# Running the second MLP inside the tile loop and writing attention output channel by token

**Profile.** How to read it: one execution, slowest core, us unless ns; L and a number is a source line. 1 busy time by engine, 2 the same in 40 slices (tenths; PEclk the granted TensorE clock), 3 DMA queues, 4 the chain that set the end, 5 groups by cost and what they waited for, 6 DMA issues and landing times.

```text
span 865.6 us, 12982 instructions
## 1 busy us (share of the span) xinstructions
PE 825.0 (95%) x4966; PEld 738.7 (85%) x4966; DVE 431.5 (50%) x775; ACT 246.2 (28%) x465; POOL 194.2 (22%) x205
## 2 busy tenths in 40 slices
PE   7779999999999999899999999999999999999998
PEld 6669879879888888788988888888888888888887
DVE  7986686886787876774324222222221322222222
ACT  2433233333323332434223212222121212222212
POOL 4673453554545444542000000000000000000000
PEclk9999999999999999999999999999999999999999
DMA  8523242342242242233101001010110101001001
GB/s 253 163 65 103 76 116 82 85 124 82 70 139 82 70 139 83 71 113 129 55 1 36 10 28 37 1 37 0 37 36 0 36 0 36 0 0 37 1 1 37
DMA packets 34289, 53.49 MB, mean 62 GB/s; under 512 B 3504, under 2 KB 26160, under 8 KB 34256
## 3 DMA queue, kind: packets, MB, share of 16 engines
q1 hardware_dynamic: 34256, 53.04, 20.4%
HBM read 43.59 MB, written 9.44 MB: 61 GB/s over the span
## 4 chain that ended last, share of the span: by engine, by line
PE 79%; DVE 13%; issue 4%; POOL 2%; ACT 0%; DMA 0%; DVEq 0%; SPq 0%; POOLq 0%
PE out_ps L819 6%; PE out_ps L817 6%; PE gate_ps L818 6%; PE gate_ps L819 6%; PE out_ps L818 6%; PE gate_ps L817 6%; PE val_ps L819 6%; PE val_ps L817 6%; PE val_ps L818 6%; PE mlp_ps L817 3%; PE mlp_ps L818 3%; PE mlp_ps L819 3%; DVE g_sb L688 3%; DVE wq_sb L695 2%; PE y_ps L912 2%
## 5 line engine op out<-in xcount | busy, mean ns | idle before, releaser
L774 DVE TENSOR_TENSOR prod<-gate,val_ps 128x512 f32<-128x512 f32 x71 | 48.8, 688 | 256.6 <-ACT gate L573 256.6
L573 ACT ACTIVATE gate<-gate_ps 128x512 f32<-128x512 f32 x71 | 42.5, 599 | 276.2 <-PE val_ps L819 276.2
L819 PE MATMUL out_ps<-wo_hi,prod_lo 128*128 128x384 f32 x288 | 97.1, 337 | 0.0
L817 PE MATMUL out_ps<-wo_hi,prod_hi 128*128 128x384 f32 x288 | 97.0, 337 | 0.0
L818 PE MATMUL out_ps<-wo_lo,prod_hi 128*128 128x384 f32 x288 | 96.7, 336 | 0.0
L819 PE MATMUL gate_ps<-y_hi,gv_lo 128*128 128x512 f32 (+1 forms) x219 | 86.0, 393 | 0.0
L818 PE MATMUL gate_ps<-y_lo,gv_hi 128*128 128x512 f32 (+1 forms) x219 | 85.8, 392 | 0.0
L817 PE MATMUL val_ps<-y_hi,gv_hi 128*128 128x512 f32 (+1 forms) x219 | 84.7, 387 | 0.0
L817 PE MATMUL gate_ps<-y_hi,gv_hi 128*128 128x512 f32 (+1 forms) x219 | 84.7, 387 | 0.0
L819 PE MATMUL val_ps<-y_hi,gv_lo 128*128 128x512 f32 (+1 forms) x219 | 84.6, 386 | 0.0
L818 PE MATMUL val_ps<-y_lo,gv_hi 128*128 128x512 f32 (+1 forms) x219 | 84.6, 386 | 0.0
(11 more groups left out here) (107 smaller groups left out, 1702.1 us busy)
## 6 DMA issues: line engine op xcount, KB each, us to landing
vrk_sb<-in_vrk SPq DMA_DIRECT2D x24, 576.0 KB, 5.4
rk_sb<-in_rkw SPq DMA_DIRECT2D x48, 192.0 KB, 3.4
wq_sb<-in_rkw SPq DMA_DIRECT2D x48, 96.0 KB, 2.3
gv_raw<-in_w_gate_val SPq DMA_DIRECT2D x24, 192.0 KB, 3.6
y_scratch<-yt_sb SPq DMA_DIRECT2D x36, 128.0 KB, 1.7
y_raw<-y_scratch SPq DMA_DIRECT2D x6, 768.0 KB, 4.4
out<-out_sb SPq DMA_DIRECT2D x5, 768.0 KB, 3.5
wo_raw<-in_w_out SPq DMA_DIRECT2D x1, 2304.0 KB, 8.9
```

The source lines that it names most:

```text
L573: nc.scalar.activation(gate[:, i, :], gate_ps[i][:, :], ACT.Sigmoid).then_inc(gate_ready, 1)
L774: nc.vector.tensor_tensor(prod[:, i, :], gate[:, i, :], val_ps[i][:, :], ALU.mult).then_inc(prod_ready, 1)
L817: nc.tensor.matmul(out_ap, hi, w_hi, start=first, stop=False)
L819: return nc.tensor.matmul(out_ap, lo, w_hi, start=False, stop=last)
```

**Old kernel.**

| | before |
|---|---|
| median time | 869.57 us (868.58 to 869.81, 3 runs) |
| the profiled execution, its time | 867.3 us |
| its span | 865.6 us |
| PE busy | 825.0 us (95%) |
| PEld busy | 738.7 us (85%) |
| DVE busy | 431.5 us (50%) |
| ACT busy | 246.2 us (28%) |
| POOL busy | 194.2 us (22%) |
| mean granted clock of TensorE, share of full speed | 0.982 |
| HBM | 43.59 MB read, 9.44 MB written |

**Reference program.**

```python
for t in range(S):
    cur = np.einsum('bhd,bhe->bhde', u[None] * kt, vt)
    y[:, :, t] = np.einsum('bhd,bhde->bhe', rt, state + cur)
    state = wt[:, :, :, None] * state + np.einsum('bhd,bhe->bhde', kt, vt)
# first MLP, d_ff 1024
h = x @ w_in
e = np.exp(h - np.max(h, axis=-1, keepdims=True))
solu = h * e / (np.sum(e, axis=-1, keepdims=True) + 1e-09)
ln = (solu - mean(solu)) / np.sqrt(var(solu) + 1e-06) * g_ln
x = ln @ w_out
# second MLP, d_ff 1536
out = (sigmoid(x @ w_gate) * (x @ w_val)) @ w_out2
```

**Patch.** The second phase is gone. A first loop of five steps (`LEAD`) runs attention and the first MLP for tiles 0 to 4 and ends with the first MLP's output product of chunk 0 (four tiles, 512 tokens). From then on every step n holds three blocks of the second MLP for the chunk finished last and, while there are tiles, the attention and first MLP work of tile n: 19 steps with both, then five with blocks alone. The scratch tensor in DRAM is gone: the first MLP's output is split from PSUM straight into `y_hi` and `y_lo`. The gate, value and output weights no longer stay in SBUF. Each block loads its 576 KB again into one of two buffers, ScalarE writes the high parts and VectorE the low parts, two blocks ahead (output weights one ahead). The output products have the weights as stationary operand and 512 tokens moving (9 matmuls of 512 columns instead of 12 of 384); the first MLP's output product moves 512 columns instead of 256.

The attention output is made directly as channel by token: `state` and `v` are stationary in slices of 32 channels, and `r` or the scores (128 columns) move, 12 and 16 matmuls a tile, each writing 32 of the 128 PSUM partitions. The transposes of y and the VectorE addition are gone. The bonus is put on the diagonal of the scores: GpSimd writes a diagonal matrix for all heads, and VectorE copies the scores over it under a mask. The hidden values of the first MLP are copied from PSUM to SBUF by ScalarE. The host reorders the rows of `w_in`, pads v, and turns the output back.

```diff
-    y_dram = nc.dram_tensor("y_scratch", [KD, P, TOKENS], fp32).ap()
-        gv_hi = tensor(ctx, "gv_hi", [P, 2 * KD * Q4, DM], fp32r)
-        gv_lo = tensor(ctx, "gv_lo", [P, 2 * KD * Q4, DM], fp32r)
+        gv_hi = tensor(ctx, "gv_hi", [P, 2, GV], fp32r)
+        gv_lo = tensor(ctx, "gv_lo", [P, 2, GV], fp32r)
...
+    LEAD = B + 1
+    PER_STEP = KF2 // B
+    STEPS = LEAD + GROUPS * B
+    BLOCKS = GROUPS * KF2
...
+            w_in_raw = tensor(over, "w_in_raw", [P, KD, FF1])
+            w_mid_raw = tensor(over, "w_mid_raw", [P, KF1, DM])
+        raw = tensor(ctx, "raw", [P, 2, GV + DM])
+        gv_hi = tensor(ctx, "gv_hi", [P, 2, GV], fp32r)
+        wo_hi = tensor(ctx, "wo_hi", [P, 2, DM], fp32r)
+        h_sb = tensor(ctx, "h_sb", [P, FF1])
...
+        gate_ps = bank("gate_ps")
+        val_ps = bank("val_ps")
+        out_ps = [bank(f"out_ps{j}") for j in range(KD)]
+        turn_ps = [bank(f"turn_ps{i}") for i in range(3)]
+
+        def y_bank(n):
+            return out_ps[0] if n < LEAD else turn_ps[0]
+
+        def lnt_bank(m, q):
+            return out_ps[1 + q] if m < LEAD - 1 else turn_ps[1 + q]
+
+        def h_bank(n, q):
+            return (gate_ps, val_ps)[q] if n < LEAD else turn_ps[1 + q]
+
+        def mlp1_bank(c, j):
+            return (turn_ps[2], out_ps[0], out_ps[1])[j] if c == 0 else turn_ps[j]
...
+            def next_raw(i):
+                if i < BLOCKS:
+                    sp.wait_ge(gv_lo_made, i - 1)
+                    sp.wait_ge(wo_lo_made, i - 1)
+                    load_raw(i)
...
+            def bonus_diagonal(m):
+                pool.wait_ge(factors_ready, m + 1)
+                at_least(pool, y_done, m - 1)
+                nc.gpsimd.tensor_tensor(scores_sb[:, m % 2, :, :],
+                                        ident[:, :].unsqueeze(1).to_broadcast([P, HEADS, C]),
+                                        factors[:, :].unsqueeze(2).to_broadcast([P, HEADS, C]),
                                         ALU.mult).then_inc(bonus_ready, 1)
...
+            def keep_scores(n):
+                if n == 0:
+                    dve.wait_ge(ident_made, 4)
+                dve.wait_ge(bonus_ready, n + 1)
+                dve.wait_ge(scores_done, n + 1)
+                mask = before[:, :].bitcast(int32).unsqueeze(1).to_broadcast([P, PAIRS, C])
+                for h in range(2):
+                    kept = scores_sb[:, n % 2, :, :].rearrange("p (a h) t -> p h a t", h=2)[:, h, :, :]
+                    last = nc.vector.copy_predicated(kept, mask, turn_ps[h][:, :].rearrange("p (a t) -> p a t", a=PAIRS))
+                last.then_inc(scores_kept, 1)
...
+            for n in range(LEAD):
+                keep_scores(n)
+                sum_factors(n + 1)
+                decays(n + 1)
+                if n == 0:
                     w_in_lo_part(1)
+                x_lo_part(n)
+                update_state(n)
+                decay_state(n + 1)
+                if n == 0:
+                    w_in_lo_part(2)
+                if n >= 1:
+                    row_max(n - 1)
+                if n == 2:
+                    for k in range(KF1):
+                        w_mid_lo_part(k)
+                if n >= 2:
+                    lnt_lo_part(n - 2, 0)
+                    lnt_lo_part(n - 2, 1)
+                if n >= 1:
+                    softmax_times_h(n - 1)
+                    normalise(n - 1)
+            row_max(LEAD - 1)
+            lnt_lo_part(LEAD - 2, 0)
+            lnt_lo_part(LEAD - 2, 1)
+            softmax_times_h(LEAD - 1)
+            gv_lo_part(0)
+            wo_lo_part(0)
+            normalise(LEAD - 1)
+            gv_lo_part(1)
+            for j in range(KD):
+                y_lo_part(0, j)
+
+            for n in range(LEAD, STEPS):
+                i0, i1, i2 = blocks_of(n)
+                if n < TILES:
+                    keep_scores(n)
+                    if n + 1 < TILES:
+                        sum_factors(n + 1)
+                prod_part(i0)
+                prod_lo_part(i0)
+                if n < TILES:
+                    x_lo_part(n)
+                    update_state(n)
+                if n <= TILES:
+                    lnt_lo_part(n - 1, 0)
+                gv_lo_part(i0 + 2)
+                wo_lo_part(i0 + 1)
+                if n <= TILES:
+                    lnt_lo_part(n - 1, 1)
+                if i0 % KF2 == 0 and i0:
+                    keep_out(i0 // KF2 - 1)
+                if n + 1 < TILES:
+                    decays(n + 1)
+                    decay_state(n + 1)
+                prod_part(i1)
+                prod_lo_part(i1)
+                gv_lo_part(i1 + 2)
+                if n < TILES:
+                    row_max(n)
+                wo_lo_part(i1 + 1)
+                if n < TILES:
+                    softmax_times_h(n)
+                if mlp1_in(n):
+                    y_lo_part(n // B - 1, 0)
+                prod_part(i2)
+                prod_lo_part(i2)
+                if n < TILES:
+                    normalise(n)
+                gv_lo_part(i2 + 2)
+                if mlp1_in(n):
+                    y_lo_part(n // B - 1, 1)
+                wo_lo_part(i2 + 1)
+                if mlp1_in(n):
+                    y_lo_part(n // B - 1, 2)
...
+            def attend(n):
+                r = rk_sb[:, n % 2, 0, :, :]
+                ps = y_bank(n)
+                pe.wait_ge(scores_kept, n + 1)
+                pe.wait_ge(state_decayed, n + 1)
+                pe.wait_ge(vrk_loaded[n % 2], nth_load(n))
+                at_least(pe, x_lo_ready, n)
+                fresh = state_starts(n)
+
+                def from_state(j, q, a, c0):
+                    if not fresh:
+                        nc.tensor.matmul(ps[Q * q:Q * (q + 1), j * P:(j + 1) * P], state[0:ROWS, n % B, a, c0:c0 + Q],
+                                         r[0:ROWS, a, :], start=True, stop=False, skip_group_check=True)
+
+                def from_scores(j, q, h, part, first, stop):
+                    return nc.tensor.matmul(ps[Q * q:Q * (q + 1), j * P:(j + 1) * P], vz(n, h, part),
+                                            scores_sb[:, n % 2, h, :], start=first, stop=stop, skip_group_check=True)
+
+                for j in range(2):
+                    for q in range(4):
+                        h = 4 * j + q
+                        from_state(j, q, h // 2, h % 2 * Q)
+                    for q in range(4):
+                        from_scores(j, q, 4 * j + q, 0, fresh, True)
+                for q in range(4):
+                    from_state(2, q, q, 2 * Q)
+                for h in range(2):
+                    for q in range(4):
+                        last = from_scores(2, q, 2 * q + h, 1, fresh and h == 0, h == 1)
+                last.then_inc(y_done, 1)
+
+            def new_state(n):
+                if state_ends(n):
+                    return
+                pe.wait_ge(kt_kept, n + 1)
+                for a in range(PAIRS):
+                    for h in range(2):
+                        into = rows(turn_ps[2], h)[:, a * SC:(a + 1) * SC]
+                        into = into.rearrange("p (s c) -> p s c", c=Q)[:, 0:3:2, :] if h == 0 else into[:, Q:SC]
+                        k0 = a * ROWS + HR * h
+                        v0 = (2 * a + h) * VZ
+                        last = nc.tensor.matmul(into, kt_sb[:, k0:k0 + D], vrk_sb[:, n % 2, v0:v0 + VZ],
+                                                start=True, stop=True)
+                last.then_inc(delta_done, 1)
...
+            def second_mlp_out(i):
+                g, f = i // KF2, i % KF2
+                pe.wait_ge(prod_lo_ready, i + 1)
+                pe.wait_ge(wo_lo_made, i + 1)
                 if f == 0:
                     at_least(pe, out_kept_act, g)
                     at_least(pe, out_kept_dve, g)
+                for j in range(KD):
+                    cols = slice(j * P, (j + 1) * P)
+                    last = three_pass(out_ps[j][:, :], wo_hi[:, i % 2, cols], wo_lo[:, i % 2, cols],
+                                      prod_hi[i % 2][:, :], prod_lo[i % 2][:, :], f == 0, f == KF2 - 1)
+                    if i == BLOCKS - 1:
+                        last.then_inc(last_done, 1)
+                if i < BLOCKS - 1:
+                    last.then_inc(out_done, 1)
...
+            for n in range(LEAD):
+                scores(n)
+                turn_keys(n)
+                if n < 2:
+                    keep_warm(KEEP_WARM)
+                if n >= 1:
+                    first_mlp_in(n - 1)
+                attend(n)
+                new_state(n)
+                if n >= 2:
+                    turn_ln(n - 2, 0)
+                    turn_ln(n - 2, 1)
+            first_mlp_in(LEAD - 1)
+            turn_ln(LEAD - 2, 0)
+            turn_ln(LEAD - 2, 1)
+            for j in range(KD):
+                first_mlp_out(0, j)
+
+            for n in range(LEAD, STEPS):
+                i0, i1, i2 = blocks_of(n)
```

(207 more changed lines are left out.)

1030 lines of the change are left out of this document (383 added, 647 removed).

**Predicted.** The prediction took TensorE to bound the kernel in both phases. It summed 870 - 5 (matmuls) - 5 (attention) - 25 (idle, clock) + 27 (lead) - 10 (DRAM, phase change) + 3 (end) to about 855 and predicted 854 us, range 828 to 900.

**Outcome.** The kernel now needs 1.1% more time.

| | before | after |
|---|---|---|
| median time | 869.17 us (4 runs) | 878.81 us (877.78 to 879.71, 4 runs) |
| ratio | 1 | 1.011, 95% interval 1.0093 to 1.0128 |
| profiled execution, its time and span | 867.3 us, 865.6 us | 879.71 us, 877.7 us |
| PE busy | 825.0 us (95%) | 794.7 us (91%) |
| DVE, ACT, POOL busy | 431.5, 246.2, 194.2 us | 573.0, 388.5, 175.9 us |

A forecast was written before the change was run, and what follows sets the result against it.

The forecast's parts named there:

- VectorE should keep up: Steps with attention and blocks: about 13 us of VectorE work a tile plus 8.5 us fits some 29 us of TensorE work.
- The idle time and the low clock of the tile loop: In 19 of 24 steps, TensorE's 6 us idle per 100 and the low clock go: about 25 us gained.
- The first loop: Five tiles of 15 to 16 us, then a 12 us output product: first block at about 118 us, 27 us lost.
- Attention output: Four 32-column slices overlap at about 0.05 us a matmul, 2.8 us a tile: no loss, 0 to 10 us gained.
- The strongest way to slower: 32-column matmuls of the attention output do not overlap: 0.107 us each, 6 us a tile, about 925 us; slower overall 0.25.
- The DRAM round trip and the phase change: Between the two phases of the kernel before: their removal gains 10 us.
- Fewer, wider matmuls: All MLP products: nearly the same columns streamed in fewer, wider matmuls, saving perhaps 5 us.
- Streaming, 576 KB a block: Blocks alone at the end: weight load of about 4 us plus splits, some 6.5 us against 6.2; 3 us lost.

**Why the prediction was wrong.**

The forecast was 854 us, with 828 to 900 as the range and 0.72 for faster. The time, 878.81 us against 869.17 (ratio 1.011, interval 1.0093 to 1.0128), lies inside that range and on the other side.

The main cause is one wait, which the forecast ruled out. In 13 of the 19 shared steps (those with both a tile's attention and blocks of the second MLP) TensorE stops for 1.7 to 2.0 us before the tile's attention output, because VectorE copies the scores only after a wait of 1.55 us for the inverse deviation, the normalisation (1.5 us) and two weight splits (1.77 and 0.55 us). With the copy moved ahead of the normalisation, and nothing else changed, the kernel took 847.15 us, 31.7 us less than the changed kernel and 2.4% less than the one before. In that run TensorE's idle time behind the first 130 us was 11.5 us instead of 35.0. Its busy time there was 9.6 us less, at a granted clock of 1.00 instead of 0.99; how much of that the copy itself brought stays open, as the kernel with fewer decay scans kept all these waits and had one dip of the clock where the changed kernel had five.

- **VectorE should keep up: the step that failed.** The forecast compared VectorE's work in a step (some 21 us) with the step's length (some 29 us) and concluded that TensorE would not wait. The work was sized well enough: VectorE is busy about 70 us in 100. But a share says nothing of order. The copy that TensorE needed next stood last in the queue. The run with the copy moved has the same VectorE work (572.1 us against 573.0) and no such wait, and the run that also left out the weight streaming cut VectorE's work by 114 us and won nothing (847.27 us). The Trainium skill, in "Perfetto Trace Analysis", section "Tensor Engine Instruction (MATMUL, LD_WEIGHTS)", says that ScalarE, VectorE and GpSimd are strictly first in, first out. The timeline here agrees: the scores were complete at about 323.8 us and their copy started at 328.80.
- **The idle time and the low clock of the tile loop, forecast to go, about 25 us: the idle time went up.** Behind the first 130 us, TensorE's idle time rose from 20.4 to 35.0 us. Only with the copy moved did it fall, to 11.5 us. That is 9 us gained, so as far as idle time goes the term was too large as well.
- **The first loop, forecast with the first block at 118 us and 27 us more idle time: the idle time was right, the length was not.** TensorE idled 27.7 us more in the first 130, but the block started at 131.2 us. A tile took 17.5 us (scores of tile 0 at 9.77 us, of tile 4 at 79.78) where 15 to 16 were forecast, and the first MLP's output product for four tiles 19.2 us where 12 were assumed; its 72 matmuls at 0.232 us are 16.7 us even without a low clock. The loop's idle time is the largest loss that remains in the 847 us kernel. VectorE's chain sets its pace: with 8.4 us of its decay scans left out, tile 5's scores came 6.8 us earlier and the kernel took 869.99 us. The granted clock of 0.79 in this stretch, against 0.95 before, was not priced, and costs little: dummy matmuls raised it to 0.93, tiles 2 to 4 kept their distances to 0.03 us, and the kernel took 880.07 us (872.64 to 883.07).
- **Attention output, forecast at 2.8 us a tile and 0 to 10 us gained: undersized.** It takes 1.67 us instead of 2.7, with 0.42 us of transposes gone and the state update's matmuls at 0.59 instead of 0.77: 1.6 us a tile, at most 38 us in 24. The overlap of the four slices was rightly expected and is stronger than the 0.05 us assumed (0.03). With the seven matmuls of a slice in a row it takes 5.04 us and the kernel 940 us. The Trainium skill, in "TensorEngine Tiling (Array Packing)", section "Key Properties", says that different tiles of the array can load weights and multiply in parallel, which is what these two runs show.
- **The strongest way to slower, no overlap and 925 us, was the wrong rival.** The slower result came from a queue's order, which had no chance of its own in the forecast.
- **The DRAM round trip and the phase change, forecast at 10 us gained: a term without a row, and TensorE had nothing to win there.** In the kernel before, TensorE does not idle where the second phase begins, at 403.8 us (length of the stretch, then busy time of PE, PEld, DVE, ACT and POOL):

```profile
400.00:420.00 20.00, 20.00 (x115) 17.44 (x115) 11.08 (x18) 10.41 (x19) 2.99 (x3) 1.00 0.39 125
420.00:440.00 20.00, 20.00 (x126) 18.67 (x125) 3.18 (x6) 3.79 (x8) 0.00 (x0) 1.00 0.19 60
```

- **Fewer, wider matmuls, forecast at 5 us: 3.5.** A block takes 6.23 us in both kernels. The first MLP's output product has 432 matmuls of 512 columns at 0.232 us instead of 864 of 256 at 0.120.
- **Streaming, 576 KB a block, forecast at 3 us in the last steps: nothing** (847.27 us without it, 847.15 with it; blocks alone take 6.23 us as before).

That the forecast of 854 us lies near the 847 us of the kernel with the copy moved is luck in part. The attention term was up to 33 us too small, and the terms for the tile loop and the phase change were 16 and 10 us too large.

**What to carry to other kernels.**

When a chain of small dependent pieces is laid into a stream of large matmuls, a busy share below one is not enough: for every engine that feeds TensorE, look at which instruction TensorE waits for next and what stands ahead of it in that engine's queue. An instruction that others wait for belongs ahead of work that is needed two blocks later, best in a gap where its engine waits anyway. And a saving in TensorE work is worth something only where TensorE sets the pace: the same attention form, put into the kernel before without moving the second MLP, took it from 869 to 901 us, although TensorE's busy time fell from 825.0 to 811.4. There the tile loop had no blocks with which to fill the waits.

**What had not been expected of the hardware.**

- Fp32 matmuls on four 32-column slices of the array, with the same 112 or 128 rows, overlap so well that 56 recorded matmuls of 128 columns, weight loads included, take 1.67 us, 0.03 us each. Neighbours on the same slice take 0.09 us each.
- VectorE instructions with two SBUF operands took far longer beside a GpSimd instruction. The low part of the product took 0.69 us at 322.97 us, with GpSimd idle, and 2.17 us at 313.17 us:

```profile
313.17 2.17 DVE L676 TENSOR_TENSOR prod_lo<-prod,prod_hi 128x512 fp32r<-128x512 f32 x1 [0.69 <-ACT prod_hi L457]
```

```profile
312.90 1.89 POOL L347 TENSOR_TENSOR scores_sb<-ident,factors 128x1024 f32<-128x1024 f32 x1
```

  It ended 0.55 us after GpSimd's. The Trainium skill, in "SBUF — State Buffer", section "Who interferes with whom", says that such a VectorE instruction contends with a GpSimd one that reads SBUF; the trace agrees. The mean of this group is 1.06 us over 72, against 0.69 us over 71 in the kernel before, where GpSimd is idle in the second phase. One of the two weight splits ahead of the late copy of the scores is such a case: 1.77 us at 326.64 us beside GpSimd, 0.96 us at 304.89 with GpSimd idle. What it costs the kernel was not measured by itself.
- Exponential and sigmoid now alternate on ScalarE, so their tables are loaded 39 times, 1.28 us each (the kernel before loads tables twice):

```profile
L452 ACT ACT_TABLE_LOAD x20 | 25.7, 1283 | 0.4
L413 ACT ACT_TABLE_LOAD x19 | 24.4, 1283 | 0.3
```

  They stand in the chain exponential, gate, product, variance, normalisation ahead of the late copy of the scores. That they lengthened the wait is argued from the order in the queue and was not tried.
